# Sinkhorn one tile earlier, the weighing on ScalarE, and the last layer's first products ahead of the last tile

**Trace summary.** One profiled execution on the slowest core, in us unless ns is written; L12 is line 12 of the kernel. 1 busy time (PEld: TensorE's weight loads), 2 busy tenths in 40 slices (PEclk: granted clock), 3 DMA queues, 4 the chain that ended last, 5 costly groups with the idle time before them and its releaser, 6 DMA issues. The chain is left out here.

```text
span 1114.2 us, 19169 instructions
## 1 busy us (share of the span) xinstructions
PE 1083.0 (97%) x6734; PEld 973.7 (87%) x6734; DVE 725.2 (65%) x1513; ACT 413.2 (37%) x959; POOL 333.6 (30%) x420
## 2 busy tenths in 40 slices
PE   9998898899999999999999999999999989999998
PEld 7776788798998989989898998989989779899997
DVE  7777978564665646666465664656657677486682
ACT  6886413241523425234151431514325332132220
POOL 1455413040412304123041221403214265054430
PEclk9999899999999999999999999999999999999999
DMA  8852111021121111111111111111111102111002
GB/s 197 190 119 69 47 49 38 22 55 39 38 57 38 56 38 38 56 38 50 44 38 54 35 44 55 38 39 38 56 57 39 38 1 76 38 35 56 27 1 85
DMA packets 91558, 59.27 MB, mean 53 GB/s; under 512 B 32720, under 2 KB 77776, under 8 KB 91504
## 3 DMA queue, kind: packets, MB, share of 16 engines
q1 hardware_dynamic: 90304, 58.27, 18.9%
q10 hardware_dynamic: 1200, 0.30, 0.1%
HBM read 56.15 MB, written 2.40 MB: 53 GB/s over the span
## 5 line engine op out<-in xcount | busy, mean ns | idle before, releaser
L1748 PE MATMUL bank<-w2h,hh 128*128 128x512 f32 x684 | 268.3, 392 | 3.7 <-DVE acc L1306 3.7
L656 POOL TENSOR_TENSOR hl<-kept_c,hh 128x320 fp32r<-128x320 f32 (+1 forms) x128 | 105.2, 822 | 549.6 <-ACT kept_c L831 549.6
L1749 PE MATMUL bank<-w2l,hh 128*128 128x512 f32 x684 | 266.9, 390 | 0.0
L1750 PE MATMUL bank<-w2h,hl 128*128 128x512 f32 x684 | 266.8, 390 | 0.0
L1301 DVE SCALAR_TENSOR_TENSOR acc<-bank,P,acc 128x512 f32<-128x512 f32 x135 | 101.3, 751 | 203.3 <-PE bank L1750 198.5
L1136 DVE TENSOR_TENSOR kept_c<-bank,kept_c 128x256 f32<-128x256 f32 (+1 forms) x440 | 185.1, 453 | 49.0 <-PE bank L1637 44.6
L1635 PE MATMUL bank<-xh,w1h 128*128 128x320 f32 (+1 forms) x704 | 210.2, 299 | 4.5 <-DVE kept_c L1136 2.1
L1636 PE MATMUL bank<-xl,w1h 128*128 128x320 f32 (+1 forms) x704 | 209.4, 297 | 0.0
L1637 PE MATMUL bank<-xh,w1l 128*128 128x320 f32 (+1 forms) x704 | 209.4, 297 | 0.0
L829 ACT ACTIVATE hh<-kept_c 128x256 fp32r<-128x256 f32 (+1 forms) x256 | 113.5, 443 | 171.5 <-DVE kept_c L1136 171.4
L741 ACT ACTIVATE kept_one<-bank 128x256 f32<-128x256 f32 (+1 forms) x88 | 34.8, 395 | 355.3 <-PE bank L1637 355.3
(11 more groups left out here) (145 smaller groups left out, 1413.7 us busy)
## 6 DMA issues: line engine op xcount, KB each, us to landing
raw<-in_moe_w SPq DMA_DIRECT2D x32, 512.0 KB, 3.6
raw<-in_moe_w SPq DMA_DIRECT2D x32, 256.0 KB, 2.8
raw<-in_moe_w SPq DMA_DIRECT2D x64, 128.0 KB, 2.7
bias<-cum_dram SPq DMA_DIRECT2D x14, 256.0 KB, 3.5
raw<-in_moe_w_a SPq DMA_DIRECT2D x12, 256.0 KB, 2.8
raw<-in_moe_w_b SPq DMA_DIRECT2D x24, 128.0 KB, 2.9
raw<-in_moe_w_out SPq DMA_DIRECT2D x6, 512.0 KB, 5.2
bias_tail<-cum_dram SPq DMA_DIRECT2D x16, 144.0 KB, 4.2
```

Source lines behind the costliest of these rows:

```text
L656: pool.tensor_tensor(hl[:, 3 - place, columns(b, s)], src[:, 0:width(s)], hh[:, place, columns(b, s)].bitcast(F32), ALU.subtract).then_inc ...
L1748: pe.matmul(bank, hh[:, place, at], w2h[:, place, :], start=(nth == 0), stop=False)
L1749: pe.matmul(bank, hh[:, place, at], w2l[:, place, :], start=False, stop=False)
L1750: ins = pe.matmul(bank, hl[:, 3 - place, at], w2h[:, place, :], start=False, stop=(nth == 3))
```

**Old kernel.**

- median of 3 runs: 1118.02 us (1116.59 to 1118.16)
- profiled execution, its own time: 1116.01 us
- its span: 1114.2 us
- PE busy: 1083.0 us (97%)
- DVE busy: 725.2 us (65%)
- ACT busy: 413.2 us (37%)
- POOL busy: 333.6 us (30%)

**Task.**

```python
def _moe_ref(x, w_gate, w1, w2):
    logits = x @ w_gate                      # 1152 x 8
    logits = logits - logits.max()
    P = np.exp(logits)
    for _ in range(8):
        P /= P.sum(1, keepdims=True) + 1e-09
        P /= P.sum(0, keepdims=True) + 1e-09
        P *= N / E
    out = np.zeros((N, D), dtype=np.float32)
    for e in range(E):
        h = np.maximum(x @ w1[e], 0.0)       # 512 -> 1024
        ye = h @ w2[e]                       # 1024 -> 512
        out += P[:, e:e + 1] * ye
    return out

def _moe2_ref(x, w_a, w_b, w_out):
    return ((x @ w_a) * (x @ w_b)) @ w_out   # 512 -> 1536 -> 512
```

**Patch.**

1. Sinkhorn: the largest logit is found one set earlier, and each of the tiles 0 to 7 of half 0's results holds one round (before: tiles 3 to 8 held six, half 1's sets the rest).
2. The low parts of the next two units of `w1`, which DVE made among those tiles, are made by POOL.
3. `acc` is weighed by ACT, within half 1's sets, and not by DVE; DVE's first additions of half 1 wait for their own tile only.
4. Closing product: PE does products 1 and 2 of the first set before it transposes the last tile; ACT keeps product 1, and DVE adds products 2 and 6, ahead of their work on the last tile. The low parts of units 2 and 3 of `w1` are made in two pieces between DVE's additions of a set.

```diff
 # POOL
-        for h in range(2):
-            half_of_sets(0, h)
+        half_of_sets(0, 0)
+
+        for place in range(2):
+            for i in range(2):
+                low_w1(2 + place, place, i)
+        half_of_sets(0, 1)
 # ACT
+        WEIGHED = [(0, 1), (2, 3, 4), (5, 6), (7, 8)]
+
+        def weigh(tile):
+            act.wait_ge(p_done, 1)
+            act.wait_ge(acc_done, tile + 1)
+            act.activation(acc[:, tile, :], acc[:, tile, :], ACT.Copy, scale=P[:, tile, 0:1]).then_inc(acc_weighed, 1)
...
-                if first and n == 3:
+                if first and n == 2:
                     act.wait_ge(top_neg, 1)
                     act.activation(P[:, :, :], P[:, :, :], ACT.Exp, bias=small[:, 2:3]).then_inc(p_exp, 1)
+                if second:
+                    for tile in WEIGHED[n]:
+                        weigh(tile)
...
-        for tile in range(2, NT):
+        for tile in range(2, NT - 1):
             high_x2(tile)
+        keep_one(8 * E, 0, 0)
+        high_x2(NT - 1)
 # DVE
-                if first and n > 0:
-                    (logits, largest, less_largest)[n - 1]()
-                if second and n == 0:
-                    sinkhorn_columns(6)
-                    sinkhorn_rows(7)
-                if second and n == 1:
-                    sinkhorn_columns(7)
-                if second and n >= 2:
-                    for tile in range(0, 5) if n == 2 else range(5, NT):
-                        weigh(tile)
-
-        def results(e, h):
-            if isinstance(e, int) and e == 0 and h == 1:
-                dve.wait_ge(acc_weighed, NT)
-            add_tile(e, h, 0)
-            add_tile(e, h, 1)
-            first = isinstance(e, int) and e == 0 and h == 0
+                if first and n < 3:
+                    (logits, largest, less_largest)[n]()
             if first:
                 dve.wait_ge(p_exp, 1)
-                sinkhorn_rows(0)
-            add_tile(e, h, 2)
-            for tile in range(3, NT):
+                sinkhorn_rows()
+
+        def results(e, h):
+            first = isinstance(e, int) and e == 0 and h == 0
+            for tile in range(NT):
                 place, i = divmod(tile - 3, 2)
-                if place < 2:
+                if first and tile < SINKHORN_ROUNDS:
+                    sinkhorn_columns(tile)
+                    if tile < SINKHORN_ROUNDS - 1:
+                        sinkhorn_rows()
+                if not first and 0 <= place < 2:
                     low_w1(4 * e + 2 * h + 2 + place, place, i)
-                if first:
-                    sinkhorn_columns(tile - 3)
-                    sinkhorn_rows(tile - 2)
                 add_tile(e, h, tile)
...
         low_x2(NT - 2)
+        add_c00(8 * E, 0, 0)
+        add_u2(8 * E, 0, 0)
         low_x2(NT - 1)
...
-                add_c00(i, n, s)
-                add_u2(i, n, s)
+                unit = {3 if g == 0 else 2: 2, 4: 3}.get(n)
+                if j > 0:
+                    add_c00(i, n, s)
+                    add_u2(i, n, s)
                 if n > 0:
                     low_ab(j - 1, n - 1, *sets[n - 1], 1)
                 add_u3(i, n, s)
+                if unit is not None:
+                    low_w1(UNITS + GC * g + unit, unit % 2, 0)
                 add_c11(i, n, s)
                 add_u4(i, n, s)
+                if unit is not None:
+                    low_w1(UNITS + GC * g + unit, unit % 2, 1)
                 add_c10(i, n, s)
 # PE
-            elif isinstance(half, int) and half == 1 and tile == 0:
-                pe.wait_ge(acc_weighed, NT)
+            elif isinstance(half, int) and half == 1 and tile < 2:
+                pe.wait_ge(acc_done, NT)
             else:
+                if isinstance(half, int) and half == 1 and tile == 2:
+                    pe.wait_ge(p_done, 1)
                 pe.wait_ge(acc_done, NT * half + tile - 2)
...
                 make_first(7, 1, u3_done, 1)
+                transpose_top()
                 make_first(5, 1, c10_done, 1)
...
-                    if first and (n, p) == (2, 6):
-                        transpose_top()
-                    if first and (n, p) == (3, 6):
+                    if first and (n, p) == (2, 6):
                         spread_top()
-                    if second and (n, p) in ((0, 6), (1, 6)):
-                        sum_columns(6 + n)
...
-                if isinstance(e, int) and half == 0 and tile >= 3:
-                    layer2(half, tile, lambda: sum_columns(tile - 3))
+                if isinstance(e, int) and half == 0 and tile < SINKHORN_ROUNDS:
+                    layer2(half, tile, lambda: sum_columns(tile))
...
-        transpose_x2(NT - 1)
...
                 for p in PRODUCTS:
+                    if j == 0 and p == 6:
+                        transpose_x2(NT - 1)
```

More of the change, by code:

```diff
@@ L291, in attention_experts_product @@
     p_exp = sem("p_exp")
+    p_done = sem("p_done")
     col_own = sem("col_own")
@@ L649, in low_first, with low_w1 @@
                                ALU.subtract).then_inc(w1_lo, 1)
+        def low_w1(unit, place, i):
+            pool.wait_ge(w1_hi, 2 * unit + i + 1)
+            blocks = slice(0, 3) if i == 0 else slice(3, 7)
+            src = raw[place][:, 1:4, :, :] if i == 0 else mixed[place][:, :, :, :]
+            pool.tensor_tensor(w1l[place][:, blocks, :, :], src, w1h[place][:, blocks, :, :].bitcast(F32),
+                               ALU.subtract).then_inc(w1_lo, 1)
         def low_hidden(i, nth, m, s, b):
@@ L894, in _ @@
         high_t(4, 1)
+        WEIGHED = [(0, 1), (2, 3, 4), (5, 6), (7, 8)]
[3 more added lines that the diff above has]
+            act.activation(acc[:, tile, :], acc[:, tile, :], ACT.Copy, scale=P[:, tile, 0:1]).then_inc(acc_weighed, 1)
         def half_of_sets(e, h):
             first = isinstance(e, int) and e == 0 and h == 0
+            second = isinstance(e, int) and e == 0 and h == 1
             for n in range(4):
@@ L964, in _ @@
                 j = len(sets) * g + n
-                keep_one(8 * E + j, n, s)
+                if j > 0:
+                    keep_one(8 * E + j, n, s)
                 if n > 0:
@@ L1269, in less_largest, with sinkhorn_rows @@
                               ALU.mult).then_inc(top_neg, 1)
-        def sinkhorn_rows(i):
+        def sinkhorn_rows():
             after(dve.tensor_reduce(small[:, 8:8 + NT], P[:, :, :], AX.X, ALU.add))
@@ L1286, in sinkhorn_columns @@
             after(dve.reciprocal(small[:, 56:56 + E], small[:, 48:48 + E]))
-            after(dve.scalar_tensor_tensor(
+            ins = dve.scalar_tensor_tensor(
                 out=P[:, :, :], in0=P[:, :, :], scalar=float(N) / E,
                 in1=small[:, 56:56 + E].rearrange("p (o e) -> p o e", o=1).broadcast_to([PART, NT, E]),
-                op0=ALU.mult, op1=ALU.mult))
+                op0=ALU.mult, op1=ALU.mult)
+            if i == SINKHORN_ROUNDS - 1:
+                ins.then_inc(p_done, 1)
+            else:
+                after(ins)
         def add_tile(e, h, tile):
@@ L1300, in add_tile @@
             dve.wait_ge(acc_done, NT * (half - 1) + tile + 1)
+            if isinstance(e, int) and e == 0:
+                dve.wait_ge(acc_weighed, tile + 1)
             dve.scalar_tensor_tensor(out=acc[:, tile, :], in0=bank[:, :], scalar=P[:, tile, bass.ds(e, 1)],
                                      in1=acc[:, tile, :], op0=ALU.mult, op1=ALU.add).then_inc(acc_done, 1)
-        def weigh(tile):
-            dve.wait_ge(acc_done, tile + 1)
-            dve.tensor_scalar(acc[:, tile, :], acc[:, tile, :], P[:, tile, 0:1], None, ALU.mult).then_inc(acc_weighed, 1)
         def half_of_sets(e, h):
             first = isinstance(e, int) and e == 0 and h == 0
-            second = isinstance(e, int) and e == 0 and h == 1
             for n in range(4):
@@ L1442, in _ @@
                     low_w2(HALVES + g, n)
[L1443 to L1446, removed]
                 add_c01(i, n, s)
```

**Outcome.** New time over old: 0.9921, so faster.

The changed kernel takes 1108.58 us (median of 4 runs, 1108.29 to 1108.82), against 1117.52 us (4 runs, 1116.59 to 1118.16) of the kernel before on the same chip: 8.9 us less, a ratio of 0.9921 with a 95% interval of 0.9903 to 0.9938. The profiled executions differ by 7.3 us (span 1106.9 against 1114.2).

What follows compares the result with a forecast made beforehand. PE was taken to bound the kernel, with the change acting where PE stands still. 10 (half 1) + 6.5 (closing product) - 1 (half 0) = 15.5 us gained, or 1102.5 us, range 1097 to 1109.

Steps and rivals of the forecast that it cites:

- The main cause of the gain: Half 1's sets and results: with Sinkhorn rounds and weighing off DVE, waits and slow clock go, about 10 us back.
- The strongest way to the other side: Half 1's kept product delayed by ACT's weighing, first sets stalled by early logits, clock down: near 1121 us; slower 0.02.
- Net, 1 us lost: Half 0: early logits and first column sum cost about 1 us each, present Sinkhorn stalls of about 1 us go.
- the column sum of tile 0: Middle of half 0's tile 0: it waits for DVE to end the sets and first rows, about 1 us.
- the early logits: Logits now in the first set, where DVE is already the later engine: estimated 1 us and a little clock lost.
- The closing product: Start of the closing product: waits of 7.2 us together and slow clocks behind; about 6.5 us come back.
- some 2 us of waits: Closing product: waits left because DVE still has the last tile's work ahead of the first set's other additions.
- The two waits: Start of closing product: 1.4 us before the last transposes and 4.0 for ACT's kept product, both removed by the reordering.
- The clock term: Closing product: clocks of 0.94 and 0.72 behind the waits, worth 1.3 and 1.7 us, with 1.5 us left.

**Why the prediction was right in direction and too large by 6.6 us.**

It forecast 1102.5 us (1097 to 1109) and 15.5 us gained; 1108.58 us and 8.9 us were measured, inside the range by 0.4 us. The traces, whose execution of the kernel before was 1.5 us faster than the median, show 7.2 us gained. Against the forecast 0.3 us are missing in half 1, 5.0 in half 0 and 3.0 in the closing product.

**The main cause of the gain** was forecast with its size. The last Sinkhorn rounds and the weighing stood in half 1's sets, where DVE adds PE's products up, and PE waited for DVE: 1.9 us to sum columns, 1.5 us for an addition, 3.7 us for the weighed `acc`, with a slow clock behind. Forecast were about 10 us (its terms add up to 10.4); half 1's sets and results went from 58.0 to 48.3 us, 9.7 us less. With the weighing put back on VectorE alone these two stages took 48.55 us, so the gain is not ACT's help. It comes from the rounds being out of the sets and from PE no longer waiting for all nine weighed tiles before its first result; no run separates these two. The strongest way to the other side that was named, ACT's weighing delaying its kept products, showed as one wait of 1.0 us.

**The step that failed** is the sum for half 0: "Net, 1 us lost", where 6.0 us were lost. Its own terms were near: the column sum of tile 0 was forecast to make PE wait about 1 us and did so for 1.5 us; the early logits were to cost 1 us and half 0's results began 0.3 us later. But the forecast counted the low parts of `w1`, moved from VectorE to GpSimd, as free, with no term of their own, on an engine that was all but idle there (0.88 us busy in 27.2). They were not: half 0's results took 32.9 us in place of 27.2. GpSimd's four subtractions, 1.8 to 2.4 us each, ran from 144.8 to 153.1 us, right over the first Sinkhorn rounds, whose steps each wait for the one before. Four of these, otherwise 0.17 to 0.23 us, took 0.55, 1.99, 1.54 and 1.08 us, each ending within 0.1 us of a GpSimd instruction's end. That made PE wait 2.64 us in tile 1 and run 3.4 us at 1.2 GHz. With GpSimd's four instructions cut to single columns the kernel took 1104.96 us and this stage 28.35; with them back on VectorE it took 1105.24 us. So the move cost about 3 us (2.9 by the ratios to before, 3.6 in the stage by the traces), some half of the missing 6.6. With the single columns this stage is 1.15 us longer than before, near the 1 us of the forecast.

The Trainium skill, page "SBUF — State Buffer", section "Who interferes with whom", has the rule for it: VectorE has one dedicated and one shared port pair, GpSimd works through the shared one, and a VectorE instruction in a two-port mode, or with two SBUF inputs against a GpSimd instruction that reads SBUF, excludes GpSimd's: whichever starts second fully blocks until the other ends. `tensor_reduce` never contends on trn2. The trace agrees: the held ones were `TENSOR_TENSOR`, `SCALAR_TENSOR_TENSOR` and `TENSOR_SCALAR` out of SBUF, each held to the end of GpSimd's; `TENSOR_REDUCE` (0.23 to 0.28 us) was not, nor were the copies from PSUM (0.69 us) or a `TENSOR_SCALAR` out of PSUM (0.17 us). By that rule GpSimd's 8.4 us could not be free under a chain of such steps.

**The closing product** was mis-sized: 6.5 us forecast (its terms add up to 6.7), 3.5 us by the traces, 3.8 us (2.3 to 5.6) when this part ran alone. The mis-sized term is "some 2 us of waits" left: in the change PE was idle for 3.3 us of this stage, and for 4.5 us when the part ran alone, with no slow stretch. The two waits did go, but PE then meets DVE's and ACT's work on tile 7 a few products later: 1.1 us for `xl`, 0.9 and 0.7 us for ACT's kept product. With the new order but the low parts of `w1` left in one block, waits for DVE's additions grew from 4.8 to 6.0 us too. So of the 5.4 us of the two waits 3.9 came back (1.1 + 1.6 + 1.2). In this new order the slower engine still had the same work ahead, and the waits moved to the next reads. The 1.8 us for `w1l` became small delays, where PE waits for single additions, of 0.1 to 0.5 us and about as much in sum. The clock term came out in number: forecast 3.0 us with 1.5 left, and the trace shows two slow stretches before and one after. But the one that is left cost next to nothing: the stage took 53.05 us without it and 53.03 with it, as DVE was the later engine there.

Last, the forecast's waits and clocks came from the trace of one execution. The kernel before took 1114.55 to 1118.41 us in 14 executions on one chip, at mean granted clocks of 0.988 to 0.991; that is 3.9 us, more than some terms of the sum.

**What to carry to other kernels.**

Before work goes to an idle GpSimd, look at what VectorE does in the same microseconds: copies and additions out of PSUM may overlap it, a chain of short SBUF-to-SBUF steps may not. A short instruction that lasts many times its usual length is a wait that the idle columns do not show; compare its end with the other engine's. When a wait of PE is to be removed by reordering, follow the engine that it waited for to the next thing that PE reads of it, and count what is left there.

**What the runs showed of the hardware.**

- A `TENSOR_SCALAR` of 9 elements per partition, one SBUF input, took 1.99 us under a GpSimd `TENSOR_TENSOR` in place of 0.17: what counts is GpSimd's instruction length, not the size of VectorE's. `RECIPROCAL` out of SBUF (0.21 us) was not held up.
- The delay is GpSimd's remaining time, so its cost depends on the phase: a GpSimd subtraction of 0.86 us for `hl` made one Sinkhorn step last 0.87 us in place of 0.23, in the change and just so with the `w1l` work cut down or back on VectorE.
- An addition of VectorE with one input in PSUM and one in SBUF (`kept_c`, from 141.57 us) took its usual 0.49 us within a GpSimd subtraction of 0.89 us (from 141.31).
- A wait of PE of 2.6 us was followed, 1.4 us after it had ended, by 3.4 us at 1.2 GHz, worth 1.7 us. At the start of the closing product the same two waits of 1.1 and 0.9 us were followed by such a stretch in the changed kernel, and by none when only the closing product was changed. With the stretch the stage took 53.03 us and without it 53.05. Without it PE shows two more waits for VectorE's additions, of 0.67 and 0.55 us: here the slow clock took the place of waits for VectorE. This compares two executions, and no run tested it by itself; why the clock fell in one of them only was not found.
